# State products per head and values in four quarters of TensorE's array, from the second batch on

### Which function is being tuned?

```python
def _attn_ref(r, k, v, w, u):
    for t in range(S):
        cur = np.einsum('bhd,bhe->bhde', u[None] * kt, vt)
        y[:, :, t] = np.einsum('bhd,bhde->bhe', rt, state + cur)
        state = w[None, :, :, None] * state + np.einsum('bhd,bhe->bhde', kt, vt)

def _moe_ref(x, w_in, conv_w, w_out):
    h = np.maximum(x @ w_in, 0.0)                  # 384 -> 1024
    ...                                            # conv_out: three taps over time
    return h * (1.0 / (1.0 + np.exp(-conv_out))) @ w_out

def _moe2_ref(x, g_ln, w_ch1, w_ch2):
    xn = (x - mu) / np.sqrt(var + 1e-06) * g_ln
    return x + np.maximum(xn @ w_ch1, 0.0) @ w_ch2    # 384 -> 1536 -> 384
```

### What was edited?

For chunks 6 to 23, `y` is split. A new step `recalled` makes the states' products, one head at a time (48 channels by 48), so that the two heads of a pair and the two token halves use four quarters of the array. `y` then adds the values' products, also in four quarters: the odd heads' scores are made with their token halves exchanged, and a second copy of the odd heads' values, with halves exchanged likewise, is loaded for them. Odd heads have a bank of their own, which is that of the even hidden tiles; `hid_read` and `hid_taken` order its two uses. States lie per head without the zero blocks, VectorE adds both heads in one instruction, and ScalarE's copies of the decayed state have 48 columns for 96. In the plan, `recalled`, `scores` of the next chunk, `y` and `kv` of the next chunk follow one another; `decay` 3 stands behind `fhi` 7 on ScalarE. `DVE_PLAN` is as before.

```diff
@@ PE_FIRST
-    ... ("ffn2", 7), ("ffn1", 9), ("y", 6), ("ffn1", 10),
+    ... ("ffn2", 7), ("recalled", 6), ("y", 6), ("ffn1", 9), ("ffn1", 10),
@@ PE_PLAN
-    ("mm1", 6), ("mm1", 7), ("y", 0), ("scores", 1), ("kv", 1), ("xt", 0), ("mm2", 1), ("mm2", 2), ("mm2", 3),
-    ("mm2", 4), ("mm2", 5), ("mm2", 6, 7), ("y", 1), ("scores", 2), ("kv", 2), ("xt", 1), ("ffn1", 0), ("ffn1", 1),
-    ("ffn1", 2), ("ffn2", 0), ("ffn1", 3), ("total", 0), ("ffn2", 1), ("ffn1", 4), ("ffn2", 2), ("ffn1", 5),
-    ("ffn2", 3), ("ffn1", 6), ("total", 1), ("ffn1", 7), ("scores", 3), ("kv", 3), ("y", 2), ("ffn2", 4),
-    ("ffn2", 5), ("ffn1", 8), ("xt", 2), ("ffn2", 6), ("ffn2", 7), ("ffn2", 8), ("ffn1", 9), ("y", 3),
-    ("ffn1", 10), ("ffn1", 11), ("xt", 3), ("ffn2", 9), ("ffn2", 10, 11)]
+    ("mm1", 6), ("mm1", 7), ("recalled", 0), ("scores", 1), ("y", 0), ("kv", 1), ("mm2", 1), ("xt", 0), ("mm2", 2),
+    ("mm2", 3), ("mm2", 4), ("mm2", 5), ("mm2", 6, 7), ("recalled", 1), ("scores", 2), ("y", 1), ("kv", 2),
+    ("ffn1", 0), ("xt", 1), ("ffn1", 1), ("ffn1", 2), ("ffn2", 0), ("ffn1", 3), ("total", 0), ("ffn2", 1),
+    ("ffn1", 4), ("ffn2", 2), ("ffn1", 5), ("ffn2", 3), ("ffn1", 6), ("total", 1), ("ffn1", 7), ("recalled", 2),
+    ("scores", 3), ("y", 2), ("kv", 3), ("ffn2", 4), ("ffn2", 5), ("ffn1", 8), ("xt", 2), ("ffn2", 6), ("ffn2", 7),
+    ("ffn2", 8), ("recalled", 3), ("y", 3), ("ffn1", 9), ("ffn1", 10), ("ffn1", 11), ("xt", 3), ("ffn2", 9),
+    ("ffn2", 10, 11)]
@@ ACT_PLAN
-    ... ("sum_hi", 1), ("fhi", 5), ("decay", 3), ("fhi", 6), ("root",), ("fhi", 7), ("xh", 2), ...
+    ... ("sum_hi", 1), ("fhi", 5), ("fhi", 6), ("root",), ("fhi", 7), ("decay", 3), ("xh", 2), ...
@@ banks
-        hid_pair, sc_pair = pair("hid"), pair("sc_ps")
-        hid = [hid_pair[:, i, :] for i in range(2)]
+        sc_pair = pair("sc_ps")
+        att_hid = ctx.enter_context(nc.psum_tensor("att_hid", [P, 3, 512], f32))
+        y_pair, hid = att_hid[:, 0:2, :], [att_hid[:, 1 + i, :] for i in range(2)]
-        att_ps = [sc_pair[:, i, :] for i in range(2)] + [bank("att_ps")]
+        att_ps = [sc_pair[:, i, :] for i in range(2)] + [att_hid[:, 0, :]]
@@ TensorE
+            def hid_read():
+                layer, u, f = at_work["hid"]
+                if layer == 0:
+                    pe.wait_ge(act_relu, F1 * u + f + 1)
+                else:
+                    pe.wait_ge(dve_fl, F2 * u + f + 1)
+
+            def hid_taken(layer, u, f):
+                if f % 2 == 0:
+                    if at_work["y"] is not None:
+                        pe.wait_ge(dve_x, at_work["y"] + 1)
+                    at_work["hid"], at_work["y"] = (layer, u, f), None
@@ scores
-                            for t in halves:
-                                last = mm(sc_pair[t, q, hp * HALF:(hp + 1) * HALF], rk_of(m)[rows, 1, hp, t],
+                            for half, t in enumerate(halves):
+                                last = mm(sc_pair[halves[half ^ q], q, hp * HALF:(hp + 1) * HALF], rk_of(m)[rows, 1, hp, t],
@@ y
+            def recalled(m):
+                state_there(pe, m, 0)
+                y_free(m)
+                hid_read()
+                at_work["y"] = m
+                for hp in range(NP):
+                    for q in range(2):
+                        rows, cols = slice(64 * q, 64 * q + D), slice(hp * D, (hp + 1) * D)
+                        for half, t in enumerate(halves):
+                            if m % CH or half:
+                                last = mm(y_pair[t, q, cols], rk_of(m)[rows, 0, hp, t], state_of(m, half)[rows, hp, :],
+                                          start=hp == 0, stop=False)
+                last.then_inc(pe_rec, 1)
...
-                for hp in range(NP) if m >= CH else ():
-                    for half, t in enumerate(halves):
-                        if c or half:
-                            mm(y_ps[t, hp * 2 * D:(hp + 1) * 2 * D], rk_of(m)[0:ROWS, 0, hp, t],
-                               state_of(m, half)[0:ROWS, hp, :], start=hp == 0, stop=False)
...
-                            last = mm(y_ps[t, cols], att_half[t, NP * q + hp, :], v_of(m)[t, cols],
+                            alone, at_rows = not c and not half, halves[half ^ q]
+                            value = v_turned[m % 2][at_rows, cols] if q else v_of(m)[t, 2 * hp * D:(2 * hp + 1) * D]
+                            last = mm(y_pair[t, q, cols], att_half[at_rows, NP * q + hp, :], value,
+                                      start=alone, stop=alone or hp == NP - 1)
@@ new_state (VectorE)
-                for q in range(2):
+                if m >= CH:
+                    new = new_ps[0:ROWS, :].rearrange("p (h e) -> p h e", h=NP)
+                    ...
+                        last = tt(behind[0:ROWS, :, :], new, behind[0:ROWS, :, :], ALU.add)
+                for q in range(2) if m < CH else ():
```

More of the change, by code:

```diff
@@ L110 @@
     ("xh", 1), ("fhi", 0), ("x2", 1), ("fhi", 1), ("x2", 2), ("sum_hi", 0), ("fhi", 2), ("halfway", 2),
-    ("square", 0), ("square", 1), ("fhi", 3), ("fhi", 4), ("square", 2), ("sum_hi", 1), ("fhi", 5), ("decay", 3),
-    ("fhi", 6), ("root",), ("fhi", 7), ("xh", 2), ("halfway", 3), ("fhi", 8), ("fhi", 9), ("fhi", 10), ("fhi", 11),
+    ("square", 0), ("square", 1), ("fhi", 3), ("fhi", 4), ("square", 2), ("sum_hi", 1), ("fhi", 5), ("fhi", 6),
+    ("root",), ("fhi", 7), ("decay", 3), ("xh", 2), ("halfway", 3), ("fhi", 8), ("fhi", 9), ("fhi", 10), ("fhi", 11),
     ("xh", 3), ("table",)]
@@ L154 @@
     ("load_w", "out1"), ("load_w", "c1_1"), ("small", "half"), ("loads", 6), ("load_w", "c1_2"),
-    ("load_w", "c2_0"), ("loads", 7), ("load_w", "c2_1"), ("load_w", "c2_2"), ("loads", 8), ("results", 0),
+    ("load_w", "c2_0"), ("loads", 7), ("load_w", "c2_1"), ("load_w", "c2_2"), ("load_v", 6), ("load_v", 7), ("loads", 8), ("results", 0),
     ("results", 1), ("results", 2)]
@@ L201, in kvs_made, with build @@
     return min(m + 1, CH - 1) if m < CH else m
-def build(nc, rk_t, rkv_n, w_t, weights, conv_w, g_ln, consts, out):
+def build(nc, rk_t, rkv_n, v_odd, w_t, weights, conv_w, g_ln, consts, out):
     f32, f32r = mybir.dt.float32, mybir.dt.float32r
@@ L259, in build @@
         const = at("const", [P, 2 * P + DM + HALF], f32)
+        state_place = top[0]
         state = [at(f"state{i}", [P, NP, 2 * D], f32) for i in range(2)]
-        state.append(at("state2", [P, NP, 2 * D], f32, att_place + 4 * H * HALF))
+        by_head = [at(f"by_head{i}", [P, NP, D], f32, state_place + i * 4 * NP * D) for i in range(3)]
+        v_turned = [at(f"v_turned{i}", [P, NP * D], f32, att_place + 4 * (H * HALF + i * NP * D)) for i in range(2)]
         factor = at("factor", [P, 7, 2, 2, NP], f32, x2_place + 8 * DM + 4 * P)
@@ L285, in build @@
         v_of = lambda m: raw_n_of(m)[:, 2, :]
-        state_of = lambda m, half=0: state[m % 2 if m < CH else (2 * m + half) % 3]
+        state_of = lambda m, half=0: state[m % 2] if m < CH else by_head[(2 * m + half) % 3]
         att_of = lambda m: first_att if m < AHEAD and m % 2 else att
@@ L316, in build @@
         ld_w = {name: sem(f"ld_w_{name}") for name in TURN}
+        ld_v = [sem(f"ld_v{i}") for i in range(2)]
         ld_wt, ld_c, ld_u, ld_half, ld_cw, ld_gl = sem("ld_wt"), sem("ld_c"), sem("ld_u"), sem("ld_half"), sem("ld_cw"), sem("ld_gl")
@@ L324, in build @@
         pe_kv = sem("pe_kv")
+        pe_rec = sem("pe_rec")
         pe_y = sem("pe_y")
@@ L402, in load_n, with load_v @@
                     ld_first[m][1] if m < AHEAD else ld_n[m % 2], 16)
+            def load_v(m):
+                sp.wait_ge(pe_y, max(m - 1, CH))
+                sp.dma_start(v_turned[m % 2][:, :], v_odd[m]).then_inc(ld_v[m % 2], 16)
             def load_w(name):
@@ L410, in loads @@
                 load_t(m)
+                if m >= CH + 2:
+                    load_v(m)
                 sp.wait_ge(pe_xt, loaded_over(m) + 1)
@@ L432, in results @@
                 sp.dma_start(out[k, :, WIDTH * u:WIDTH * u + n], x2[:, k, 0:n]).then_inc(st_out[k], 16)
-            each_unit(SP_PLAN, {"loads": loads, "results": results, "load_t": load_t, "load_n": load_n,
+            each_unit(SP_PLAN, {"loads": loads, "results": results, "load_t": load_t, "load_n": load_n, "load_v": load_v,
                                 "load_w": load_w, "small": load_small}, SP_FIRST)
@@ L441, in _ @@
             mm = nc.tensor.matmul
-            at_work = {"scores": 0, "means": 0}
+            at_work = {"scores": 0, "means": 0, "hid": None, "y": None}
+            def hid_read():
[9 more added lines that the diff above has]
+                    at_work["hid"], at_work["y"] = (layer, u, f), None
             def split_product(ps, lh, ll, rh, rl, start, stop):
@@ L500, in kv, with y_free @@
                 last.then_inc(pe_kv, 1)
+            def y_free(m):
+                if before(m) >= 0:
+                    pe.wait_ge(act_xh, before(m) + 1)
+                    pe.wait_ge(dve_xl, before(m) + 1)
```

(49 more changed lines are left out.)

### Where does the old version spend its time?

How to read it: one execution, slowest core, us unless ns; L and a number is a source line. 1 busy time by engine, 2 the same in 40 slices (tenths; PEclk the granted TensorE clock), 3 DMA queues, 4 the chain that set the end, 5 groups by cost and what they waited for, 6 DMA issues and landing times.

```text
span 618.2 us, 12480 instructions
## 1 busy us (share of the span) xinstructions
PE 608.3 (98%) x5092; PEld 551.5 (89%) x5092; DVE 411.7 (67%) x680; ACT 307.6 (50%) x654; POOL 136.7 (22%) x145
## 2 busy tenths in 40 slices
PE   8899999999999999999999999999999999999997
PEld 4778899999999999999999999989999999999996
DVE  6899987797553896545975538965459754386344
ACT  3988653485532574323855325843238542275321
POOL 5710163203412203510034122035100330000200
PEclk9999999999999999999999999999999999999999
DMA  8944130302212222021022122220210200010001
GB/s 276 300 168 168 31 140 2 113 1 70 69 31 69 83 70 69 1 69 44 3 69 69 31 69 83 71 69 1 69 44 4 68 1 1 1 44 2 1 0 44
DMA packets 11912, 38.93 MB, mean 63 GB/s; under 512 B 1872, under 2 KB 4816, under 8 KB 11856
## 3 DMA queue, kind: packets, MB, share of 16 engines
q1 hardware_dynamic: 11856, 38.14, 18.8%
HBM read 33.41 MB, written 4.72 MB: 62 GB/s over the span
## 4 chain that ended last, share of the span: by engine, by line
PE 90%; DVE 6%; DMA 1%; ACT 1%; issue 1%; SPq 0%; POOL 0%; DVEq 0%; ACTq 0%; POOLq 0%
PE hid L447 13%; PE acc L447 13%; PE acc L449 13%; PE acc L448 13%; PE hid L448 13%; PE hid L449 13%; PE att_ps L532 3%; PE att_ps L525 2%; PE sc_ps L467 2%; PE att_ps L548 1%; DVE w_lo L945 1%; PE sc_ps L487 1%; DMA const<-consts 1%; DVE conv_sb L1031 1%; DVE conv_sb L1033 1%
## 5 line engine op out<-in xcount | busy, mean ns | idle before, releaser
L447 PE MATMUL acc<-ring_hi,w_hi 128*128 128x440 f32 (+1 forms) x420 | 154.1, 367 | 0.3 <-DVE ring_lo L1044 0.3
L449 PE MATMUL acc<-ring_hi,w_lo 128*128 128x440 f32 (+1 forms) x420 | 151.7, 361 | 0.0
L448 PE MATMUL acc<-ring_lo,w_hi 128*128 128x440 f32 (+1 forms) x420 | 151.4, 361 | 0.0
L1081 DVE SCALAR_TENSOR_TENSOR ring_lo<-hid,ring_hi 128x440 fp32r<-128x440 f32 (+1 forms) x84 | 50.9, 610 | 103.6 <-ACT ring_hi L781 103.2
L781 ACT ACTIVATE ring_hi<-hid 128x440 fp32r<-128x440 f32 (+1 forms) x84 | 44.7, 533 | 107.0 <-PE hid L449 107.0
L447 PE MATMUL hid<-x_hi,w_hi 128*128 128x440 f32 (+1 forms) x252 | 93.6, 371 | 0.1
L448 PE MATMUL hid<-x_lo,w_hi 128*128 128x440 f32 (+1 forms) x252 | 91.6, 363 | 0.0
L449 PE MATMUL hid<-x_hi,w_lo 128*128 128x440 f32 (+1 forms) x252 | 91.2, 362 | 0.0
L447 PEld LDWEIGHTS acc<-ring_hi,w_hi 128*128 128x128 f32 x420 | 78.8, 188 | 6.9 <-issue 0.9
L449 PEld LDWEIGHTS acc<-ring_hi,w_lo 128*128 128x128 f32 x420 | 78.8, 188 | 5.0
L448 PEld LDWEIGHTS acc<-ring_lo,w_hi 128*128 128x128 f32 x420 | 78.9, 188 | 4.5
(11 more groups left out here) (163 smaller groups left out, 971.0 us busy)
## 6 DMA issues: line engine op xcount, KB each, us to landing
raw_n<-rkv_n SPq DMA_DIRECT2D x22, 576.0 KB, 4.6
rk<-rk_t SPq DMA_DIRECT2D x22, 448.0 KB, 3.8
w_raw<-weights SPq DMA_DIRECT2D x10, 768.0 KB, 7.2
out<-x SPq DMA_DIRECT2D x18, 220.0 KB, 2.1
first_raw_n<-rkv_n SPq DMA_DIRECT2D x2, 576.0 KB, 11.8
first_rk<-rk_t SPq DMA_DIRECT2D x2, 448.0 KB, 8.6
out<-x SPq DMA_DIRECT2D x3, 218.0 KB, 2.1
const<-consts SPq DMA_DIRECT2D x1, 192.0 KB, 6.4
```

Of the source, the lines that this page charges most:

```text
L447: mm(ps, lh, rh, start=start, stop=False)
L448: mm(ps, lh, rl, start=False, stop=False)
L449: return mm(ps, ll, rh, start=False, stop=stop)
L1081: stt(ring_lo[:, tile % RING, 0:n], hid[f % 2][:, 0:n], 0.0, f32_of(ring_hi[:, tile % RING, 0:n]), ALU.max, ALU.subtract).then_inc(dve_fl, 1)
```

### How long did it take before?

| what | before |
|---|---|
| median of 3 runs | 621.64 us |
| profiled execution's span | 618.2 us |
| PE (TensorE) busy | 608.3 us, 98% of the span |
| DVE (VectorE) busy | 411.7 us, 67% |
| ACT (ScalarE) busy | 307.6 us, 50% |
| chain that ended last | PE 90%, DVE 6%, ACT 1% |
| DMA queue, share of 16 engines | 18.8% |

### What happened to the run time?

Run time went up by 4.3%.

The kernel after takes 648.53 us (median of 4 runs, 646.39 to 650.07) against 621.49 us before (also four runs): 1.0433 times the time before, with a 95% interval of 1.0408 to 1.0458, or 27 us more. The profiled executions' spans are 648.2 and 618.2 us, 30.0 us apart; the profiled execution of the kernel after is the slowest of its four (650.07 us), so its trace shows a little more than the medians do.

What follows compares the result with a forecast made beforehand. The prediction took TensorE, busy for 98% of the span, to bound the kernel. Its terms, -15.3 + 14.1 + 4.8 + 6.0 + 4.3 = +13.9 us on 621.6, gave 635 us, range 627 to 640.

Steps and rivals of the forecast that it cites:

- the two long kinds of wait: TensorE's waits for VectorE's read of a hidden tile, 14.1 us in all, and for the fourth chunk's x_sum, 6.0 us.
- The wait for hidden tile 6 (8 in unit 0): Third chunks of five units, and chunk 6: early state products wait for VectorE's tile read, 2.35 us each, 14.1 us.
- The wait for the fourth chunk's sum: Two units with a fourth chunk: ffn1 10 waits for x_sum behind ffn1 9's low part and Newton step, 6.0 us.
- The first chunk's wait for relu 6: A unit's first chunk waits for relu 6, ending at 307.30 where its block began at 306.34: 4.8 us.
- off the path: VectorE's joined state additions were taken not to affect the time; no term in the sum.
- The second chunks' saving lost: Second chunks fill latency between mm2 and ffn1; their chain ends little earlier, so 5 x 0.85 = 4.3 us is lost.
- The products' saving: State and value products in four quarters: about 0.85 us less per chunk, 15.3 us for 18 chunks.
- The rival that the prediction named: Shared bank's readers keep ahead of TensorE, only second chunks' saving lost: 610.6 us; faster by over 0.2% had chance 0.08.

### Why was the prediction wrong?

The forecast was slower, 635 us with a range of 627 to 640; the kernel took 648.5 us. The direction and the two long kinds of wait were right. The step that failed is that each wait was counted at its length alone: the sum had no term for TensorE's clock, which fell to half behind every long wait and cost 15 to 18 us.

- **What the prediction left out, and the main cause of its miss.** Each long wait was counted at its length alone. Behind each of the eight, TensorE's granted clock stood at 0.50 for 3.4 or 6.8 us. Busy time times lost clock makes that 17.7 us in all, nearly as much as the 20.5 us of waits; the trace of the kernel without these waits makes it about 15. With the six waits of 2.41 us filled by unused products, so that their time was spent but not idle, the kernel took 636.2 us for 648.5. The kernel before with three such waits of 2.41 us and nothing else took 633.3 us for 621.4: one of the three brought a half-clock stretch, 3.4 us on top of 7.2 us of waits. "TensorE: Matmul & The Clock Gate" in the Trainium skill, in its part 1, says the gate passes half of the clock's pulses until activity releases it; the 0.50 agrees.
- **The wait for hidden tile 6 (8 in unit 0), "14.1 us" for six: right.** The bank of the odd heads is that of the even hidden tiles, and VectorE reads the last such tile only behind a 2.90 us reciprocal. The trace after has six waits of 2.41 us, 14.5 us. With only this read moved ahead of the reciprocal these waits and the half clock behind them were gone, and the kernel took 624.0 us.
- **The wait for the fourth chunk's sum, "3.0 us each, 6.0 us": right.** Two waits of 3.01 us. With only the sum moved ahead of the low part of tile 9 and the Newton step it took 637.4 us.
- **The first chunk's wait for relu 6, "5 x 0.96 = 4.8 us": this term failed.** No such wait is in the trace after; the prediction took ScalarE's read of hidden tile 6 to come as late as before. Before, ScalarE's read of that tile began 0.71 us after the last product ahead of the block had started (306.76 against 306.05); after, 0.38 us before it (321.99 against 322.37). The read before waited 0.49 us for a buffer that VectorE frees, and VectorE's state addition ahead of that is now one instruction of 0.35 us and no longer two in 0.72. The prediction had put these additions off the path. How much of the 1.1 us comes from them wasn't tried.
- **The second chunks' saving lost, 4.3 us: the trace agrees.** With both long kinds of wait removed, unit 2 shows the second chunk's block and its transposition 0.44 us shorter, a new wait of 0.31 us for the chunk's sum included, and the stretch up to the third chunk 0.45 us longer (22.5 us before; 23.2 us with the 0.25 us transposition in it).
- **The products' saving, "about 0.85 us less per chunk": right only where other products stand between.** The block of unit 3's first chunk, transposition included, shrank from 3.19 to 2.28 us. Where the state products and the values' products are neighbours, in 6 of 18 chunks, the second set waits 0.29 us for the first and the net is 0.3 us: about 3.3 us less than the sum took.

Put together: the forecast of 13.9 us, 0.4 us more for the longer waits, 15.4 to 17.7 us for the clock, 4.8 us less for the wait that never came and 3.3 us more for the smaller saving make 28 to 31 us more than before, against 27.0 us between the medians and 30.0 us between the profiled spans. That the two smaller errors nearly cancel is luck. The rival that the prediction named, with the readers of the shared bank ahead of TensorE, was put at 610.6 us; with the three VectorE steps moved it came about, at 614.6 us.

The main cause of the measured outcome: the shared bank makes TensorE idle for 2.4 to 3.0 us at eight places, 20.5 us in all, and each idle time is followed by a stretch at half clock, 15 to 18 us in all. Moving three VectorE steps of `DVE_FIRST` and `DVE_PLAN` removes both: 614.6 us, 33.9 us less, with everything else of the change in place. That is 6.8 us less than the kernel before. It is the change and the three moves together; the moves alone, in the kernel before, were not run, but TensorE has no wait there that they could take away.

### What carries over to other kernels?

When a change lets an idle time of some microseconds into a TensorE that was never idle, price it twice: its length, and half of the busy time of the stretch at half clock that may follow. Before two uses share a bank, list the step that frees it each way and look at what stands ahead of it in that engine's own order; here a 2.90 us reciprocal and a Newton step stood there, and an exchange of neighbours in the order was worth 33.9 us, five times the 6.8 us that were left as gain. Put other work between two sets of products of which the second waits for the first on the same engine; here that is 0.29 us each time.

### What did the hardware show?

- An idle time of 2.41 us was enough for the granted clock to fall from 1.00 to 0.50, but not always. It fell behind all six such waits of the kernel after, and behind one of three in the kernel before with waits added. Of the two 3.01 us waits that stayed with the six filled, one brought it. Waits of 0.3 and 0.5 us never did, nor did one of 1.26 us in the kernel before. What decides between them stayed open. "TensorE: Matmul & The Clock Gate" in the Trainium skill, in its part 1, says that the count of slow matmuls at a kernel's start differs between runs of one kernel. No run here shows a slow start (the granted clock was 1.00 in the first 5 us of the kernel before). What differs here within one run is the length of the stretches behind a wait, 3.4 us in five cases and 6.8 us in three.
- The half clock isn't always there when work resumes: in unit 3 of the kernel after the first 32 state products took 0.68 us as at full clock, in unit 2 they took 1.10 us.
- 32 float32 products of 48 columns in four quarters took 0.68 us from first start to last end at the granted clock 1.00. In every chunk from 6 on the values' products wait by semaphore for the states' products. Where the scores' products stood between the two sets, each set began before the one ahead had ended (at 322.68, 323.17 and 323.64 us in unit 3, each set 0.67 or 0.68 us long); where the two sets were neighbours, TensorE idled 0.29 us between them.
